# Padded, wider token tiles and a new order of VectorE's work in a fused attention and MLP kernel

## The chip, the cores and the metric

One Trainium2 chip, one core. The metric is the device time of one execution in microseconds, lower is better.

## The reference

Sixteen pairs of heads (4 batches x 8 heads, S = 576, D = 64) go through causal attention that is mixed with a linear-attention memory; the result, 2304 tokens of 512, goes through two MLPs without residuals. All in float32; inputs are scaled as in the fragment's last lines.

```python
# attention, per batch and head
scores = where(causal, -1e9, q @ k.T / sqrt(64))
a = exp(scores - max); a /= a.sum(-1) + 1e-9
local = a @ v
q_p = where(q > 0, q, exp(q) - 1) + 1
mem_out = (q_p @ M_prev) / (q_p . z_prev + 1e-6)
g = 1 / (1 + exp(-beta))
x = g * mem_out + (1 - g) * local           # -> (2304, 512)
# MLP 1: w_in (512, 2048), w_out (2048, 512)
h = x @ w_in
g = where(h >= 1, h, where(h <= -1, 0, (h + 1) ** 2 / 4))
x = g @ w_out
# MLP 2: the same shapes
h = x @ w_in2
out = (h * sigmoid(h)) @ w_out2
# inputs: q, k, z_prev, beta x8; v x5.136; M_prev x7.515; w_in x4.283
```

## The kernel before

Every float32 product is made of three matmuls of rounded parts (hi, lo), accumulated in PSUM. The attention stage handles one pair of heads at a time, with the next pair's scores inside the present pair's turns (transposes), and leaves x transposed in the tile X. The MLPs run in six tiles of 384 tokens. For each tile there are 16 steps; a step is `up` (four chunks of 128 of the model width, 12 matmuls of 384 columns) and `down` (12 matmuls of 384 in layer 0, 9 of 512 in layer 1), and `up` runs two steps ahead of `down`. Between the two, VectorE and ScalarE apply the activation and split it (`chain`). The X slices of the next tile are split into xparts during the present tile. GpSimd splits the weights; ScalarE helps for the second MLP's.

Of the kernel before, what the change touches and what calls it, by code (L numbers as in the profile page):

```python
# [17 lines left out]
def build(nc, qT, kT, qN, vN, mN, zN, bN, w_in1, w_out1, w_in2, w_out2, out):  # L18
# [11 lines left out]
    TT = 384  # L30
    TILES = TOK // TT
    SUB = TT // P
# [5 lines left out]
    assert 2 * D == P and PAIRS == KC and TILES % 2 == 0 and TAIL == D and FULL == 4  # L38
# [7 lines left out]
    with ExitStack() as ctx:  # L46
# [7 lines left out]
        X = sb("X", [P, KC, TOK])  # L54
        stage = sb("stage", [P, 3, BANK])
        half_col = sb("half_col", [P, 1])
# [42 lines left out]

        xparts = sb("xparts", [P, 2, 2, KC, TT], F32R)  # L100
        xhi, xlo = xparts[:, :, 0], xparts[:, :, 1]
# [11 lines left out]
        xsum = flat[:, 7 * BANK - CUT:7 * BANK - CUT + S]  # L113

# [29 lines left out]
        b_in, k_in, q_in, z_in = sem("b_in"), sem("k_in"), sem("q_in"), sem("z_in")  # L144
# [29 lines left out]
        LENT = FC - 2  # L174
        w_hi2 = sem("w_hi2")
        act_passed = sem("act_passed")
# [27 lines left out]
        def _(sp):  # L204
            def load_k(p):
                if p:
                    sp.wait_ge(lo_done, 2 * p - 1)
                sp.dma_start(kraw[:], kT[p]).then_inc(k_in, 16)

            def load_q(p):  # L210
                if p:
                    sp.wait_ge(lo_done, 2 * p)
                sp.dma_start(qraw[:], qT[p]).then_inc(q_in, 16)
# [30 lines left out]
            load_q(0)  # L244
            for e in range(2):
                sp.dma_start(braw[e * D:(e + 1) * D], bN[e:e + 1, :].broadcast_to([D, 12])).then_inc(b_in, 16)
            load_n(0)
            load_k(1)
            load_q(1)
# [22 lines left out]
            def store(it, tile, m):  # L272
                slot = (tile * SUB + m) % SLOTS
                if m == 1:
                    sp.wait_ge(acc_dve, it * 2 + DONE1 + tile + 1)
                else:
                    sp.wait_ge(acc_act, it * 4 + DONE1 + tile * 2 + m // 2 + 1)
                sp.dma_start(out[bass.ds(it * (2 * TT) + (tile * SUB + m) * P, P)],
                             ostage[:, slot, :]).then_inc(o_free[slot], 16)

            for slot in range(SLOTS):
                sp.sem_inc(o_free[slot], 16)
            with sp.Fori(0, TILES // 2 - 1) as it:
                for tile in range(2):
                    for m in range(SUB):
                        store(it, tile, m)
            for u in range(2 * SUB - 1):
                store(TILES // 2 - 1, u // SUB, u % SUB)


            sp.wait_ge(acc_act, 2 * TILES + DONE1)
            sp.dma_start(out[TOK - P:TOK, :], stage[:, 0, :]).then_inc(o_last, 16)
            for slot in range(SLOTS):
                sp.wait_ge(o_free[slot], 16 * (1 + TILES * SUB // SLOTS - slot))
# [4 lines left out]
        def _(pool):  # L299
            def split_part(u):  # L300
# [14 lines left out]
            def high_k(p):  # L315
                pool.wait_ge(k_in, 16 * (p + 1))
                if p >= 2:
                    pool.wait_ge(s_full, UNITS * (p - 1))
                nc.gpsimd.tensor_copy(khi[p % 2][:], kraw[:]).then_inc(hi_done, 1)

            def high_q(p):
                pool.wait_ge(q_in, 16 * (p + 1))
                nc.gpsimd.tensor_copy(qhi[p % 2][:], qraw[:]).then_inc(hi_done, 1)
# [102 lines left out]
        def _(act):  # L426

            act.wait_ge(q_in, 16)
# [16 lines left out]
            def split_x(parity, tok, k_):  # L445
                nc.scalar.copy(xhi[:, parity, k_, :], X[:, k_, bass.ds(tok, TT)]).then_inc(xhi_done, 1)

# [39 lines left out]
            phi_part_1(0)  # L487
            for c in range(2):
                exps(0, c)
            phi_part_2(0)  # L490
            for c in range(2, NB):
                exps(0, c)
            for p in range(NPAIR):
# [4 lines left out]
                if made_here < NPAIR:  # L498
                    phi_part_1(made_here)
                empty_main(p, T_M20, 2, 0)  # L500
                if made_here < NPAIR:
                    phi_part_2(made_here)
                if more:
                    exps(p + 1, 0)
                    exps(p + 1, 1)
# [4 lines left out]
                else:  # L510
                    split_x(0, 0, 0)
                    split_x(0, 0, 1)
                empty_tail(p)
                if not more:
                    split_x(0, 0, 2)
                    split_x(0, 0, 3)
# [16 lines left out]
            def chain(layer, it, step):  # L533

                f = step % FC
                n = it * (2 * FC) + N1 * layer + step
                a = act_t[:, f % SLOTS, :]
# [3 lines left out]
                else:  # L541
                    act.wait_ge(h_full, n + 1)
                    act.wait_ge(glo_done, n - 1)
                    nc.scalar.activation(a, ps[:, f % H_BANKS, 0:TT], ACT.Sigmoid).then_inc(a_act, 1)  # L544
                act.wait_ge(h_free, n + H_BANKS + 1)
                act.wait_ge(g_free, n + 1)
                nc.scalar.copy(ghi[:, f % SLOTS, :], a).then_inc(ghi_done, 1)  # L547

            def tile_out(layer, it, tile, final):

                if layer == 0:
                    for d in range(ACCS):

                        act.wait_ge(acc_full, it * (2 * (KC - 1)) + tile * (KC - 1) + d + 1)
                        act.sem_inc(act_passed, 1)
                        nc.scalar.copy(X[:, d, bass.ds(it * (2 * TT) + tile * TT, TT)],
                                       ps[:, 4 + d, 0:TT]).then_inc(acc_act, 1)
                    return
                for m in (0, 2):
                    slot, turn = (tile * SUB + m) % SLOTS, (tile * SUB + m) // SLOTS  # L560

                    if final and m == SUB - 1:
                        act.wait_ge(g_free, 2 * N1 + SLOTS)
                        nc.scalar.copy(stage[:, 0, :], ps[:, 4 + m, :]).then_inc(acc_act, 1)
                        return
                    if m < SUB - 1:
                        act.wait_ge(acc_full, it * (2 * (SUB - 1)) + TILES * (KC - 1) + tile * (SUB - 1) + m + 1)
                    else:
                        act.wait_ge(g_free, it * (2 * FC) + N1 + tile * FC + FC + SLOTS)
                    act.wait_ge(o_free[slot], it * (16 * SUB) + 16 * (turn + 1))  # L570
                    nc.scalar.copy(ostage[:, slot, :], ps[:, 4 + m, :]).then_inc(acc_act, 1)

            def body(layer, it, last):
                for step in range(2 * FC):
                    tile, f = step // FC, step % FC
                    if step + 1 < 2 * FC or not last:
                        chain(layer, it, step + 1)
                    elif layer == 0:
                        chain(1, 0, 0)
                    if 4 <= f < 4 + KC and not (last and tile and layer):  # L580


                        wraps = last and tile
                        if wraps and f == 4:
                            act.wait_ge(acc_dve, TILES * ACCS)
                        split_x((tile + 1) % 2, 0 if wraps else it * (2 * TT) + (tile + 1) * TT, f - 4)
                    if layer == 0 and last and tile and 2 <= f < LENT + 2:

                        act.wait_ge(g_free, SLOTS + (TILES - 1) * FC + f - 1)
                        for part in range(2):  # L590
                            u = 2 * (FC + f - 2) + part
                            landed(act, u)
                            nc.scalar.copy(W[f - 2][:, 2 * part, :], stage[:, u % 3, :]).then_inc(w_hi2, 1)  # L593
                    if f == FC - 1:
                        tile_out(layer, it, tile, last and tile == 1)
# [3 lines left out]
            for layer in range(2):  # L599
                with act.Fori(0, TILES // 2 - 1) as it:  # L600
                    body(layer, it, False)
                body(layer, TILES // 2 - 1, True)
# [3 lines left out]
        def _(dve):  # L606
            nc.vector.memset(turned[:, 0, 0:BANK], 0.0).then_inc(zeros, 1)
            dve.sem_inc(x_free, 1)

            def low_k(p):  # L610
                dve.wait_ge(hi_done, max(1, 2 * p))
                nc.vector.tensor_tensor(klo[p % 2][:], kraw[:], khi[p % 2][:].bitcast(F32),
                                        ALU.subtract).then_inc(lo_done, 1)

            def low_q(p):
# [4 lines left out]
                nc.vector.tensor_tensor(qlo[p % 2][:], qraw[:], qhi[p % 2][:].bitcast(F32),  # L620
# [47 lines left out]
            def split_x(split, parity, tok, k_):  # L668
# [422 lines left out]
```

## Time and profile before

| what | value |
|---|---|
| median of 3 runs | 1017.05 us (1016.93 to 1017.32) |
| profiled execution, its own time | 1017.42 us |
| its span | 1015.6 us |
| TensorE (PE) busy | 1000.6 us, 99% |
| VectorE (DVE) busy | 488.1 us, 48% |
| ScalarE (ACT) busy | 414.2 us, 41% |
| GpSimd (POOL) busy | 271.6 us, 27% |
| mean granted TensorE clock | 0.998 of full speed |
| attention stage | to 211.0 us |
| both MLPs, to the last matmul | 211.0 to 1012.4 us |

The busy time of an engine is the union of its instructions' spans. Matmul spans overlap: one of 384 columns is shown as 0.33 us, while the next starts 0.17 to 0.18 us later. The pace of matmuls is therefore read from their starts, not from their durations. The times of stages are from the chain of waits.

### The profile page before, as it was taken

The numbers are of one execution on the slowest core, as the hardware profiler recorded it, in microseconds if no ns is written. First come the engines' busy times: TensorE is split into PE (matmuls) and PEld (weight loads), VectorE is DVE, ScalarE is ACT, GpSimd is POOL, SyncE is SP. The second block draws the span as 40 slices with busy tenths as digits, with TensorE's granted clock in tenths as the row PEclk, the third lists the DMA queues.
The fourth block names the chain that finished last, engine by engine and source line by source line (L and its number), as shares of the span: only waits on it lengthen the run. The fifth ranks groups of instructions, "written<-read, shape, count | busy, mean of one in ns | idle before, by whom it ended". The sixth has DMA issues, their size and how long they took to land.

```text
span 1015.6 us, 16011 instructions
## 1 busy us (share of the span) xinstructions
PE 1000.6 (99%) x6042; PEld 919.5 (91%) x6042; DVE 488.1 (48%) x1030; ACT 414.2 (41%) x936; POOL 271.6 (27%) x293
## 2 busy tenths in 40 slices
PE   7999999999999999999999999999999999999998
PEld 4777777789999999999999999999999999999997
DVE  5999989856444444444444433323223233232222
ACT  5888888733232332332323553222223232232222
POOL 6999999689300000000000664000000000000000
PEclk9999999999999999999999999999999999999999
DMA  6444545224200000000000441000000000000000
GB/s 185 149 138 138 148 140 156 72 84 115 62 1 2 0 0 0 0 0 1 1 1 1 125 125 53 1 31 2 1 31 0 0 31 0 31 1 1 32 1 32
DMA packets 38395, 47.99 MB, mean 47 GB/s; under 512 B 3264, under 2 KB 21696, under 8 KB 38336
## 3 DMA queue, kind: packets, MB, share of 16 engines
q1 hardware_dynamic: 38336, 47.20, 15.5%
q8 instruction: 37, 0.61, 0.2%
q14 instruction: 22, 0.18, 0.1%
HBM read 42.47 MB, written 4.72 MB: 46 GB/s over the span
## 4 chain that ended last, share of the span: by engine, by line
PE 96%; POOL 1%; ACT 1%; DVE 1%; issue 1%; POOLq 0%; DVEq 0%
PE ps L970 26%; PE ps L969 26%; PE ps L968 26%; PE ps L901 4%; PE ps L846 4%; PE ps L821 3%; PE ps L920 1%; PE ps L833 1%; PE ps L894 1%; PE ps L933 1%; PE ps L871 1%; PE ps L887 1%; PE ps L880 0%; DVE prob L636 0%; PE ps L881 0%
## 5 line engine op out<-in xcount | busy, mean ns | idle before, releaser
L970 PE MATMUL ps<-xparts,W 128*128 128x384 f32 x768 | 257.8, 336 | 0.0
L968 PE MATMUL ps<-xparts,W 128*128 128x384 f32 x768 | 257.6, 335 | 0.0
L969 PE MATMUL ps<-xparts,W 128*128 128x384 f32 x768 | 257.2, 335 | 0.0
L760 DVE TENSOR_TENSOR glo<-act_t,ghi 128x384 fp32r<-128x384 f32 x192 | 112.4, 585 | 220.0 <-ACT ghi L547 220.0
L547 ACT CAST ghi<-act_t 128x384 fp32r<-128x384 f32 x192 | 98.7, 514 | 229.3 <-PE ps L970 209.0
L312 POOL TENSOR_TENSOR W<-stage,W 128x512 fp32r<-128x512 f32 x64 | 86.9, 1366 | 319.1 <-ACT W L593 316.0
L968 PEld LDWEIGHTS ps<-xparts,W 128*128 128x128 f32 x768 | 144.2, 188 | 4.2
L969 PEld LDWEIGHTS ps<-xparts,W 128*128 128x128 f32 x768 | 144.2, 188 | 4.1
L970 PEld LDWEIGHTS ps<-xparts,W 128*128 128x128 f32 x768 | 144.1, 188 | 0.0
L968 PE MATMUL ps<-ghi,W 128*128 128x384 f32 x384 | 128.3, 334 | 0.0
L969 PE MATMUL ps<-glo,W 128*128 128x384 f32 x384 | 128.3, 334 | 0.0
L970 PE MATMUL ps<-ghi,W 128*128 128x384 f32 x384 | 128.3, 334 | 0.0
L540 ACT ACTIVATE act_t<-act_t,half_col 128x384 f32<-128x384 f32 x96 | 59.2, 617 | 167.9 <-DVE act_t L752 167.9
L970 PE MATMUL ps<-W,ghi 128*128 128x512 f32 x288 | 113.9, 396 | 0.0
L969 PE MATMUL ps<-W,ghi 128*128 128x512 f32 x288 | 113.7, 395 | 0.0
L758 DVE TENSOR_TENSOR act_t<-ps,act_t 128x384 f32<-128x384 f32 x96 | 53.5, 557 | 123.1 <-ACT act_t L544 123.1
L968 PE MATMUL ps<-W,glo 128*128 128x512 f32 x288 | 111.9, 389 | 0.0
L544 ACT ACTIVATE act_t<-ps 128x384 f32<-128x384 f32 x96 | 47.2, 492 | 117.6 <-PE ps L970 117.6
L754 DVE TENSOR_TENSOR act_t<-ps,act_t 128x384 f32<-128x384 f32 x96 | 53.6, 558 | 65.8 <-ACT act_t L540 65.8
L752 DVE TENSOR_SCALAR act_t<-ps 128x384 f32<-128x384 f32 x96 | 53.3, 556 | 54.5 <-PE ps L970 54.5
L452 ACT ACTIVATE prob<-prob,negmax 128x128 f32<-128x128 f32 (+3 forms) x128 | 70.9, 558 | 6.1 <-DVE negmax L636 6.1
L968 PEld LDWEIGHTS ps<-ghi,W 128*128 128x128 f32 x384 | 72.1, 188 | 0.0
(106 smaller groups left out, 1366.0 us busy)
## 6 DMA issues: line engine op xcount, KB each, us to landing
stage<-in_moe_w_in SPq DMA_DIRECT2D x32, 256.0 KB, 2.9
stage<-in_moe_w_out SPq DMA_DIRECT2D x32, 256.0 KB, 2.7
qraw<-in_qT SPq DMA_DIRECT2D x16, 320.0 KB, 3.4
vn<-in_vN SPq DMA_DIRECT2D x16, 320.0 KB, 4.9
kraw<-in_kT SPq DMA_DIRECT2D x16, 288.0 KB, 2.8
qn<-in_qN SPq DMA_DIRECT2D x16, 288.0 KB, 5.0
zb<-in_zN SPq DMA_DIRECT2D x32, 144.0 KB, 3.7
out_x<-ostage SPq DMA_DIRECT2D x17, 256.0 KB, 2.0
```

What stands on the lines that cost most here:

```text
L312: nc.gpsimd.tensor_tensor(W[f][:, 2 * half + 1, :], stage[:, u % 3, :], W[f][:, 2 * half, :].bitcast(F32), ALU.subtract).then_inc(w_split, 1)
L452: nc.scalar.activation(a, a, ACT.Exp, bias=negmax[:, p % 2, c:c + 1], scale=-1.0, accum_out=rowsum[:, p % 2, c:c + 1]).then_inc(exp_done, 1)
L540: nc.scalar.activation(a, a, ACT.Square, bias=half_col[:], scale=0.5).then_inc(a_act, 1)
L544: nc.scalar.activation(a, ps[:, f % H_BANKS, 0:TT], ACT.Sigmoid).then_inc(a_act, 1)
L547: nc.scalar.copy(ghi[:, f % SLOTS, :], a).then_inc(ghi_done, 1)
L752: nc.vector.tensor_scalar(a, h, -1.0, 1.0, ALU.max, ALU.min).then_inc(a_dve, 1)
L754: nc.vector.tensor_tensor(a, h, a, ALU.max).then_inc(h_free, 1)
L758: nc.vector.tensor_tensor(a, h, a, ALU.mult).then_inc(h_free, 1)
L760: nc.vector.tensor_tensor(glo[:, f % SLOTS, :], a, ghi[:, f % SLOTS, :].bitcast(F32), ALU.subtract).then_inc(glo_done, 1)
L968: nc.tensor.matmul(dst, w_lo_, x_hi_, start=first, stop=False)
L969: nc.tensor.matmul(dst, w_hi_, x_lo_, start=False, stop=False)
L970: return nc.tensor.matmul(dst, w_hi_, x_hi_, start=False, stop=last)
```

## The change

- Tiles of 512 tokens: four of 512 and one of 256, instead of six of 384. The loops of the MLPs are unrolled in full.
- The lo part of x is written over X itself, whose chunks get a stride of 2560 instead of 2304 elements (the padding). The hi part has a tile of its own.
- ScalarE no longer takes part in splitting the second MLP's weights.
- The raw k and q of pair 1 have buffers of their own (in probT) and are loaded right behind those of pair 0. VectorE splits k of pair 1 before the maxima of pair 0 and q of pair 1 after the fourth of them. In later pairs the first two row steps come before `to_x`.
- The first tile's x is split inside the last two pairs, and TensorE runs `up(0, 0, 0)` and `up(0, 0, 1)` inside the last pair.
- The warm-up matmuls have 256 columns instead of 512.
- In layer 1 VectorE empties two of a tile's four blocks, where it emptied one of three; in the last tile each engine empties one.

The core of the diff:

```diff
-    TT = 384
-    TILES = TOK // TT
-    SUB = TT // P
+    TT = 512
+    T0 = list(range(0, TOK, TT))
+    TN = [min(TT, TOK - t0) for t0 in T0]
+    TILES = len(T0)
+
+    PAD = -TOK % BANK
+
+    SPLIT_AT = [(4, 5, 6, 7), (2, 6, 10, 13)]
...
+        own = ExitStack()
+        X = sb("X", [P, KC, TOK + PAD], where=own)
+        own.close()
+        xlo = sb("xlo", [P, KC, TOK + PAD], F32R)
...
-        xparts = sb("xparts", [P, 2, 2, KC, TT], F32R)
-        xhi, xlo = xparts[:, :, 0], xparts[:, :, 1]
+        xhi = sb("xhi", [P, 2, KC, TT], F32R)
...
+        def k_raw(p):
+            return probT[:, 0, 0, :] if p == 1 else kraw[:]
+
+        def q_raw(p):
+            return probT[:, 1].rearrange("p j s -> p (j s)")[:, 0:MAIN + P] if p == 1 else qraw[:]
...
                 if layer == 1 and half == 0:
-                    pool.wait_ge(g_free, SLOTS + (TILES - 1) * FC + f + 1)
+                    pool.wait_ge(g_free, (TILES - 1) * FC + f + 1)
                 landed(pool, u)
-                if layer == 1 and f < LENT:
-                    pool.wait_ge(w_hi2, 2 * f + half + 1)
-                else:
-                    nc.gpsimd.tensor_copy(W[f][:, 2 * half, :], stage[:, u % 3, :]).then_inc(w_hi, 1)
-                    pool.wait_ge(w_hi, u + 1 if layer == 0 else u + 1 - 2 * LENT)
+                nc.gpsimd.tensor_copy(W[f][:, 2 * half, :], stage[:, u % 3, :]).then_inc(w_hi, 1)
+                pool.wait_ge(w_hi, u + 1)
...
-            phi_part_1(0)
             for c in range(2):
                 exps(0, c)
+            phi_part_1(0)
+            for c in range(2, 4):
+                exps(0, c)
             phi_part_2(0)
-            for c in range(2, NB):
+            for c in range(4, NB):
                 exps(0, c)
+            act.wait_ge(lo_done, 4)
...
                 if made_here < NPAIR:
                     phi_part_1(made_here)
+                else:
+                    if more:
+                        act.wait_ge(lo_done, 2 * NPAIR)
+                    split_x(0, 0, 2 * (p + 2 - NPAIR))
                 empty_main(p, T_M20, 2, 0)
                 if made_here < NPAIR:
                     phi_part_2(made_here)
+                else:
+                    split_x(0, 0, 2 * (p + 2 - NPAIR) + 1)
                 if more:
...
+            low_k(1)
+            dve.wait_ge(made, 6)
+            for c in range(4):
+                maximum(0, c)
+            low_q(1)
+            for c in range(4, NB):
+                maximum(0, c)
             dve.wait_ge(gate_exp, 1)
             nc.vector.tensor_scalar(gate[:, 1, :], gate[:, 0, :], 1.0, None, ALU.add).then_inc(gate_step, 1)
             dve.wait_ge(gate_step, 1)
             nc.vector.reciprocal(gate[:, 0, :], gate[:, 1, :]).then_inc(gate_step, 1)
             dve.wait_ge(gate_step, 2)
             nc.vector.tensor_scalar(local[:], gate[:, 0, 0:2 * PAIRS], -1.0, 1.0, ALU.mult, ALU.add).then_inc(gate_step, 1)
-            dve.wait_ge(made, 6)
-            for c in range(6):
-                maximum(0, c)
-            low_k(1)
-            for c in range(6, NB):
-                maximum(0, c)
-            low_q(1)
             dve.wait_ge(made, 14)
             for p in range(NPAIR):
                 more, more2 = p + 1 < NPAIR, p + 2 < NPAIR
                 if p:
+                    rows(p, 0)
+                    rows(p, 1)
                     to_x(p - 1)
-                empty_second(p)
-                if p == 0:
-                    for step in range(2):
-                        norms(0, step)
-                rows(p, 0)
-                rows(p, 1)
+                    empty_second(p)
+                else:
+                    empty_second(0)
+                    norms(0, 0)
+                    norms(0, 1)
+                    rows(0, 0)
+                    rows(0, 1)
                 if more:
                     for c in range(4):
                         maximum(p + 1, c)
+                if not more:
+                    split_x(0, 0, 2)
+                    split_x(0, 0, 3)
                 rows(p, 2)
                 rows(p, 3)
                 if more:
...
                     maximum(p + 1, 8)
                 if more2:
                     low_q(p + 2)
+                elif more:
+
+                    dve.sem_inc(h_free, H_BANKS)
+                    split_x(0, 0, 0)
+                    split_x(0, 0, 1)
                 if more:
                     for step in range(2):
                         norms(p + 1, step)
-            dve.sem_inc(h_free, H_BANKS)
-            for k_ in range(KC):
-                split_x(k_, 0, 0, k_)
             to_x(NPAIR - 1)
...
+            def up(layer, tile, f):
+                t, cols = TILES * layer + tile, slice(0, TN[tile])
+                tok = slice(T0[tile], T0[tile] + TN[tile])
+                pe.wait_ge(w_split, (layer * FC + f + 1) * 2)
+                if f == 0:
+                    pe.wait_ge(xlo_done, (t + 1) * KC)
+                pe.wait_ge(h_free, t * FC + f + 1)
+                for k_ in range(KC):
+                    last = three(ps[:, f % H_BANKS, cols], W[f][:, 0, k_ * P:(k_ + 1) * P],
+                                 W[f][:, 1, k_ * P:(k_ + 1) * P], xhi[:, t % 2, k_, cols], xlo[:, k_, tok],
+                                 k_ == 0, k_ == KC - 1)
+                last.then_inc(h_full, 1)
+
 
             pe.wait_ge(zeros, 1)
             for _i in range(WARM):
-                nc.tensor.matmul(ps[:, 7, :], turned[:, 0, 0:P], turned[:, 0, 0:BANK], start=True, stop=True)
+                nc.tensor.matmul(ps[:, 7, 0:2 * P], turned[:, 0, 0:P], turned[:, 0, 0:2 * P], start=True, stop=True)
             for s in range(FULL):
                 score(0, s)
             score_tail(0, 0)
...
                 if p == 0:
                     turn_corner(p)
                 turn_one(p, T_M30, 3, 0)
+                if not more:
+                    up(0, 0, 0)
                 turn_one(p, T_M21, 2, 1)
                 if more:
                     score_tail(p + 1, 0)
...
                 turn_tail(p)
                 if more:
                     score_tail(p + 1, 1)
+                else:
+                    up(0, 0, 1)
...
+            def second_down(tile, f):
+                slot, blocks = f % SLOTS, TN[tile] // P
+                pe.wait_ge(glo_done, (TILES + tile) * FC + f + 1)
+                for m in range(blocks):
+                    if f == 0:
+                        if tile == 0 and m == 0:
+                            pe.wait_ge(acc_act, DONE1)
+                            pe.wait_ge(acc_dve, DONE1)
+                        if tile:
+                            pe.wait_ge(acc_dve if m % 2 else acc_act, DONE1 + 2 * (tile - 1) + m // 2 + 1)
+                    last = three(ps[:, 4 + m, :], ghi[:, slot, m * P:(m + 1) * P], glo[:, slot, m * P:(m + 1) * P],
+                                 W[f][:, 2, :], W[f][:, 3, :], f == 0, f == FC - 1)
+                    if f == FC - 1 and m < blocks - 1:
+                        last.then_inc(acc_full, 1)
+                last.then_inc(g_free, 1)
+
+
+            steps = [(layer, tile, f) for layer in range(2) for tile in range(TILES) for f in range(FC)]
+            AHEAD = 2
+            for n, (layer, tile, f) in enumerate(steps):
+                if n + AHEAD < len(steps):
+                    up(*steps[n + AHEAD])
                 if layer == 0:
+                    first_down(tile, f)
+                else:
+                    second_down(tile, f)
```

## Rows read from the trace of the kernel before

**Rows 1.** Timeline, TensorE and VectorE, head: start us, us, instructions, idle before
```profile
1.47 7.27 PE L933 MATMUL ps<-turned 128*128 128x512 f32 x10 [1.47 <-DVE turned L607]
...
5.25 0.84 DVE L620 TENSOR_TENSOR qlo<-qraw,qhi 128x640 fp32r<-128x640 f32 x1
...
17.10 0.40 PE L821 MATMUL ps<-khi,qlo 64*128 64x128 f32 x2 [3.82 <-DVE qlo L620]
```

**Rows 2.** Chain of waits, last pair: start us, us, what
```profile
205.38 0.93 ACT xparts L446 x2
...
211.02 0.38 PE ps L968
```

**Rows 3.** Timeline, TensorE, second MLP
```profile
830.20 0.39 PE L968 MATMUL ps<-W,glo 128*128 128x512 f32 x1
...
832.28 0.33 PE L968 MATMUL ps<-xparts,W 128*128 128x384 f32 x1
...
834.39 0.39 PE L968 MATMUL ps<-W,glo 128*128 128x512 f32 x1
```

More of the change, by code:

```diff
@@ L530, in _, with chain @@
                     phi_part_2(2)
[L533 to L537, printed above, removed]
+            def chain(layer, tile, f):
+                n = (TILES * layer + tile) * FC + f
+                a = act_t[:, f % SLOTS, 0:TN[tile]]
                 if layer == 0:
@@ L543, in chain @@
                     act.wait_ge(glo_done, n - 1)
-                    nc.scalar.activation(a, ps[:, f % H_BANKS, 0:TT], ACT.Sigmoid).then_inc(a_act, 1)
+                    nc.scalar.activation(a, ps[:, f % H_BANKS, 0:TN[tile]], ACT.Sigmoid).then_inc(a_act, 1)
                 act.wait_ge(h_free, n + H_BANKS + 1)
[L546 to L557, printed above, removed]
+                if n >= SLOTS:
+                    act.wait_ge(g_free, n + 1 - SLOTS)
@@ new lines, in chain, with first_out, second_out @@
+                nc.scalar.copy(ghi[:, f % SLOTS, 0:TN[tile]], a).then_inc(ghi_done, 1)
+            def first_out(tile):
+                for d in range(ACCS):
+                    act.wait_ge(acc_full, tile * (KC - 1) + d + 1)
+                    nc.scalar.copy(X[:, d, T0[tile]:T0[tile] + TN[tile]], ps[:, 4 + d, 0:TN[tile]]).then_inc(acc_act, 1)
+            def second_out(tile):
+                if tile == TILES - 1:
+                    act.wait_ge(g_free, 2 * TILES * FC)
+                    nc.scalar.copy(stage[:, 0, :], ps[:, 5, :]).then_inc(acc_act, 1)
@@ L570, in tile_out @@
[L570 to L595, printed above, removed]
@@ L599, in _ @@
             for layer in range(2):
-                with act.Fori(0, TILES // 2 - 1) as it:
-                    body(layer, it, False)
-                body(layer, TILES // 2 - 1, True)
+                for tile in range(TILES):
+                    last = tile == TILES - 1
+                    for f in range(FC):
+                        if f + 1 < FC:
+                            chain(layer, tile, f + 1)
+                        elif not last:
+                            chain(layer, tile + 1, 0)
+                        elif layer == 0:
+                            chain(1, 0, 0)
+                        if f in SPLIT_AT[last] and not (last and layer):
+                            k_ = SPLIT_AT[last].index(f)
+                            if last and k_ == 0:
+                                act.wait_ge(acc_dve, ACCS * 2)
+                            split_x(layer + last, (tile + 1) % TILES, k_)
+                    if layer == 0:
+                        first_out(tile)
+                    else:
+                        second_out(tile)
         @block.vector
         def _(dve):
-            nc.vector.memset(turned[:, 0, 0:BANK], 0.0).then_inc(zeros, 1)
+            nc.vector.memset(turned[:, 0, 0:2 * P], 0.0).then_inc(zeros, 1)
             dve.sem_inc(x_free, 1)
@@ L782, in body, with first_out @@
[L782 to L796 removed]
+            def first_out(tile):
+                for d in range(ACCS, KC):
+                    if d < KC - 1:
+                        dve.wait_ge(acc_full, tile * (KC - 1) + d + 1)
+                    else:
+                        dve.wait_ge(g_free, tile * FC + FC)
+                    nc.vector.tensor_scalar(X[:, d, T0[tile]:T0[tile] + TN[tile]], ps[:, 4 + d, 0:TN[tile]], 1.0, None,
+                                            ALU.mult).then_inc(acc_dve, 1)
@@ new lines, in second_out @@
+            def second_out(tile):
+                for m in ((0,) if tile == TILES - 1 else (1, 3)):
+                    u = T0[tile] // P + m
+                    if m < 3:
+                        dve.wait_ge(acc_full, TILES * (KC - 1) + tile * (KC - 1) + m + 1)
+                    else:
+                        dve.wait_ge(g_free, (TILES + tile) * FC + FC)
+                    if u >= SLOTS:
+                        dve.wait_ge(o_free[u % SLOTS], 16 * (u // SLOTS))
+                    nc.vector.tensor_copy(ostage[:, u % SLOTS, :], ps[:, 4 + m, :]).then_inc(acc_dve, 1)
@@ L800, in _ @@
             for layer in range(2):
-                with dve.Fori(0, TILES // 2 - 1) as it:
-                    body(layer, it, False)
-                body(layer, TILES // 2 - 1, True)
+                for tile in range(TILES):
+                    last = tile == TILES - 1
+                    for f in range(FC):
+                        if f + 1 < FC:
+                            chain(layer, tile, f + 1)
+                        elif not last:
+                            chain(layer, tile + 1, 0)
+                        elif layer == 0:
+                            chain(1, 0, 0)
+                        if f in SPLIT_AT[last] and not (last and layer):
+                            k_ = SPLIT_AT[last].index(f)
+                            if last and k_ == 0:
+                                dve.wait_ge(acc_act, ACCS * 2)
+                            split_x(layer + last, (tile + 1) % TILES, k_)
+                    if layer == 0:
+                        first_out(tile)
+                    else:
+                        second_out(tile)
         @block.tensor
@@ L1018, in _, with first_down @@
-            AHEAD = 2
-            def body(layer, it, last):
-                for step in range(2 * FC):
-                    if step + AHEAD < 2 * FC or not last:
-                        up(layer, it, step + AHEAD)
-                    elif layer == 0:
-                        up(1, 0, step + AHEAD - 2 * FC)
-                    down(layer, it, step)
-            pe.sem_inc(g_free, SLOTS)
-            for step in range(AHEAD):
-                up(0, 0, step)
-            for layer in range(2):
-                with pe.Fori(0, TILES // 2 - 1) as it:
-                    body(layer, it, False)
-                body(layer, TILES // 2 - 1, True)
+            def first_down(tile, f):
+                slot, cols = f % SLOTS, slice(0, TN[tile])
+                pe.wait_ge(glo_done, tile * FC + f + 1)
+                for d in range(KC):
+                    if f == 0:
+                        pe.wait_ge(acc_act if d < ACCS else acc_dve, tile * ACCS + d % ACCS + 1)
+                    last = three(ps[:, 4 + d, cols], W[f][:, 2, d * P:(d + 1) * P], W[f][:, 3, d * P:(d + 1) * P],
+                                 ghi[:, slot, cols], glo[:, slot, cols], f == 0, f == FC - 1)
+                    if f == FC - 1 and d < KC - 1:
+                        last.then_inc(acc_full, 1)
+                last.then_inc(g_free, 1)
```

192 lines of the change are left out of this document (56 added, 136 removed).

## The prediction

> TensorE bounds both stages, so only its idle time and the pace of its matmuls can change the end.
>
> Head. The five warm-up matmuls hold TensorE until about 8.7 us, while the first qlo is finished at 5.25 + 0.84 = 6.1; at half their width they end near 5.7. The scores of pair 1 then wait 3.82 us for VectorE, until 17.10 [rows 1]. With both raw loads early and the two splits not behind all nine maxima, I expect them 3 us sooner. Some of that is lost again because GpSimd and ScalarE pace pairs 0 to 2: 2.5 us gained. Later pairs run back to back on TensorE, every 12.05 us, and I expect nothing there.
>
> Last pair. TensorE waits about 1.5 us, mostly for ScalarE, before the MLP begins at 211.0 [rows 2]; two MLP steps fill that. But VectorE starts their chain only behind the last to_x, so the first `down` step may wait about as long: 0.5 us gained.
>
> MLP, 211.0 to 1012.4. The column count is the same. Twelve 384-wide matmuls take 2.11 us, 0.458 ns a column; nine 512-wide ones take 2.08 us, 0.451 [rows 3]. All 1.77 million columns at 0.451 make 798.7 us, 2.7 less than before. In the kernel's last steps, without `up` between, 512-wide ones take only 0.229 us (estimated limit 7 us gained); I take 4. The 256-wide tile should keep that pace, since 288-wide score matmuls follow each other at 0.13 us. The unrolled loops add no wait I can see.
>
> Sum: 2.5 + 0.5 + 4 = 7 us, so 1010.0 us, range 1004.5 to 1014.5. Faster by over 0.2% 0.86, same 0.08, slower 0.06.
>
> The strongest way to the other side: 512-wide reads of x from its large tile run slower, as some of the 384-wide ones now do at 0.18; 10 ns on each of 1536 such matmuls adds 15 us and gives about 1021 us.

## The result and the profile after

| what | before | after |
|---|---|---|
| median | 1017.05 us | 1011.79 us (5 runs, 1011.52 to 1012.92) |
| ratio to before | | 0.9956, 95% interval 0.9944 to 0.9968 |
| profiled execution, its span | 1017.42, 1015.6 us | 1012.92, 1011.1 us |
| TensorE busy | 1000.6 us | 989.5 us |
| VectorE busy | 488.1 us | 481.2 us |
| ScalarE busy | 414.2 us | 382.6 us |
| GpSimd busy | 271.6 us | 292.2 us |
| mean granted TensorE clock | 0.998 | 0.994 |

The change makes the kernel 5.3 us faster. The profiled execution is the longest of the five after the change; why its head is longer than in other executions is said below.

**The head.** TensorE's timeline of the changed kernel, the lines that answer to [rows 1]: start us, us, instructions, and in brackets the idle time before.

```profile
1.19 4.63 PE L949 MATMUL ps<-turned 128*128 128x256 f32 x10 [1.19 <-DVE turned L599]
6.21 0.41 PE L819 MATMUL ps<-khi,qlo 64*128 64x128 f32 x2 [0.38 <-DVE qlo L612]
...
12.34 0.33 PE L819 MATMUL ps<-khi,qlo 64*128 64x128 f32 x2 [0.70 <-DVE negmax L628]
```

The first scores start at 6.2 instead of 8.7 us and those of pair 1 at 12.3 instead of 17.1. Of these 4.8 us half is lost again further on: the values of pair 2 (the products of the probabilities and v) start at 49.67 instead of 52.10 us. From there each pair takes 12.05 us, as before.

Part of that loss is the clock. In this execution TensorE's granted clock is 0.83 between 30 and 40 us (stretch, length, TensorE busy, granted clock, DMA share, GB/s):

```profile
30.00:40.00 10.00, 9.82 (x71) 0.83 0.44 125
```

Nine of the kernels below leave the head as it is. Eight of their traces have a clock of 1.00 there, and their pair 2 starts between 48.03 and 48.77 us; the ninth has 0.83 too, and 49.88 us. The kernel before had 1.00. So the head gains 2.4 us in this execution and 3.3 to 4.1 us in those eight.

**The MLPs.** TensorE's timeline of the changed kernel in the second MLP, to be held against [rows 3].

```profile
830.22 0.39 PE L930 MATMUL ps<-W,ghi 128*128 128x512 f32 x1
...
832.03 0.39 PE L929 MATMUL ps<-xhi,W 128*128 128x512 f32 x1
...
834.75 0.39 PE L929 MATMUL ps<-W,glo 128*128 128x512 f32 x1
...
837.47 0.39 PE L929 MATMUL ps<-xhi,W 128*128 128x512 f32 x1
```

From the first row to the last there are 32 intervals in 7.25 us, 0.2266 us each; before, the nine 512-wide matmuls of a step came every 0.231. In the 256-wide tile the starts are 0.12 us apart, wherever TensorE does not wait. TensorE's timeline of the kernel before, in its first MLP, where all matmuls have 384 columns:

```profile
400.36 0.33 PE L968 MATMUL ps<-ghi,W 128*128 128x384 f32 x1
...
402.27 0.33 PE L970 MATMUL ps<-ghi,W 128*128 128x384 f32 x1
```

Eleven intervals in 1.91 us are 0.1735 us each. From 256 to 384 and from 384 to 512 columns the interval grows by 0.053 to 0.054 us, 0.417 ns a column; what is left over at each width is 13 ns a matmul.

**New waits.** The waits of TensorE in the changed kernel: engine and line, what ended the wait, us in total, times, longest us.

```profile
PE ps L929 <- DVE glo L758: 4.9, 4, 2.4
PE ps L929 <- POOL W L317: 2.7, 1, 2.7
...
PE ps L929 <- issue: 1.3, 1, 1.3
```

L929 is a matmul of either MLP product (`up` or `down`); the kernel before had no wait in its MLPs. The longest wait for glo is at the very first `down`. VectorE's timeline there, and TensorE's row behind it:

```profile
214.35 0.76 DVE L681 TENSOR_TENSOR X<-ps,turned 128x576 f32<-128x576 f32 x1 [8.15 <-PE ps L899]
215.02 0.68 DVE L751 TENSOR_SCALAR act_t<-ps 128x512 f32<-128x512 f32 x1
216.50 0.69 DVE L753 TENSOR_TENSOR act_t<-ps,act_t 128x512 f32<-128x512 f32 x1 [0.79 <-ACT act_t L547]
217.87 1.73 DVE L758 TENSOR_TENSOR glo<-act_t,ghi 128x512 fp32r<-128x512 f32 x1 [0.68 <-ACT ghi L555]
```

```profile
219.66 0.50 PE L929 MATMUL ps<-ghi,W 128*128 128x512 f32 x1 [2.37 <-DVE glo L758]
```

GpSimd was subtracting a block of weights (1.26 us from 217.79 us) beside that last row of VectorE, which takes 0.69 us elsewhere. VectorE had stood idle for 8.15 us with the first step's sums ready in PSUM, because `to_x` (L681) stands ahead of the chain in its order. The other waits, 5.2 us, lie at the end of the first MLP's 256-wide tile. VectorE there:

```profile
603.84 1.54 DVE L758 TENSOR_TENSOR glo<-act_t,ghi 128x256 fp32r<-128x256 f32 x1 [0.47 <-ACT ghi L555]
605.31 0.41 DVE L751 TENSOR_SCALAR act_t<-ps 128x256 f32<-128x256 f32 x1
606.29 0.42 DVE L753 TENSOR_TENSOR act_t<-ps,act_t 128x256 f32<-128x256 f32 x1 [0.57 <-ACT act_t L547]
607.19 0.86 DVE L758 TENSOR_TENSOR glo<-act_t,ghi 128x256 fp32r<-128x256 f32 x1 [0.47 <-ACT ghi L555]
607.98 1.74 DVE L663 TENSOR_TENSOR xlo<-X,xhi 128x512 fp32r<-128x512 f32 x1
609.64 0.41 DVE L751 TENSOR_SCALAR act_t<-ps 128x256 f32<-128x256 f32 x1
```

A step takes TensorE 24 x 0.12 = 2.9 us, but VectorE's steps (the starts of L751) follow each other on average every 3.36 us between 575.07 and 605.31. Undisturbed, with a glo of 0.42 us, the step from 575.07 would end at 577.38, after 2.3 us; the step of a 512-wide tile, where TensorE takes 5.4, ends 3.5 us behind its start:

```profile
395.42 0.69 DVE L751 TENSOR_SCALAR act_t<-ps 128x512 f32<-128x512 f32 x1
396.90 0.69 DVE L753 TENSOR_TENSOR act_t<-ps,act_t 128x512 f32<-128x512 f32 x1 [0.79 <-ACT act_t L547]
398.28 0.69 DVE L758 TENSOR_TENSOR glo<-act_t,ghi 128x512 fp32r<-128x512 f32 x1 [0.69 <-ACT ghi L555]
```

What GpSimd did beside the glo of 603.84 and that of 607.19:

```profile
603.81 1.29 POOL L317 TENSOR_TENSOR W<-stage,W 128x512 fp32r<-128x512 f32 x1
607.17 0.61 POOL L315 CAST W<-stage 128x512 fp32r<-128x512 f32 x1
```

The `xlo` of 1.74 us is the last split of x for the second MLP; it ends at 609.72, and TensorE's first matmul of that MLP starts at 609.82. The waits name GpSimd there, but its first weight blocks for that MLP were split from 565.82 us on; the end of VectorE's split is what fits. Behind the wait the clock is down. A window of the changed kernel: stretch, length, busy us (instructions) of TensorE, its weight load, VectorE, ScalarE and GpSimd, then the granted clock, the DMA engines' share and GB/s.

```profile
600.00:620.00 20.00, 16.04 (x94) 14.03 (x93) 10.86 (x15) 7.45 (x15) 19.28 (x20) 0.91 0.46 131
```

And its chain of waits, where 512-wide matmuls take 0.43 us instead of 0.23:

```profile
612.10 0.43 PE ps L929
612.53 0.43 PE ps L930
612.95 0.43 PE ps L931
```

### The profile page after: what moved, and what is told of

Its sections match the earlier page's. It is cut to its first block, busy times and chain, and to the rows that moved or that the text cites. A ratio compares the mean times of both kernels' runs of the same rounds, so it can differ in the third digit from the quotient of the medians.

```text
span 1011.1 us, 14061 instructions
## 1 busy us (share of the span) xinstructions
PE 989.5 (98%) x5466; PEld 823.1 (81%) x5466; DVE 481.2 (48%) x943; ACT 382.6 (38%) x831; POOL 292.2 (29%) x321
## 4 chain that ended last, share of the span: by engine, by line
PE 91%; DVE 5%; ACT 2%; issue 1%; POOL 1%; DMA 0%; SPq 0%; POOLq 0%
PE ps L929 25%; PE ps L930 25%; PE ps L931 25%; PE ps L899 4%; PE ps L844 4%; PE ps L819 3%; DVE glo L758 2%; PE ps L918 1%; PE ps L831 1%; PE ps L892 1%; ACT act_t L547 1%; PE ps L869 1%; PE ps L885 1%; DVE act_t L753 1%; ACT ghi L555 1%
## 5 line engine op out<-in xcount | busy, mean ns | idle before, releaser
L929 PE MATMUL ps<-xhi,W 128*128 128x512 f32 (+1 forms) x640 | 236.4, 369 | 4.0 <-POOL W L317 2.7
L930 PE MATMUL ps<-xlo,W 128*128 128x512 f32 (+1 forms) x640 | 236.1, 369 | 0.0
L931 PE MATMUL ps<-xhi,W 128*128 128x512 f32 (+1 forms) x640 | 235.9, 369 | 0.0
L758 DVE TENSOR_TENSOR glo<-act_t,ghi 128x512 fp32r<-128x512 f32 (+1 forms) x160 | 119.5, 747 | 224.3 <-ACT ghi L555 224.3
L555 ACT CAST ghi<-act_t 128x512 fp32r<-128x512 f32 (+1 forms) x160 | 92.5, 578 | 235.8 <-PE ps L931 213.8
L929 PEld LDWEIGHTS ps<-xhi,W 128*128 128x128 f32 x640 | 120.9, 189 | 25.3 <-POOL W L317 2.9
L930 PEld LDWEIGHTS ps<-xlo,W 128*128 128x128 f32 x640 | 121.0, 189 | 20.6
L931 PEld LDWEIGHTS ps<-xhi,W 128*128 128x128 f32 x640 | 121.0, 189 | 20.2
L547 ACT ACTIVATE act_t<-act_t,half_col 128x512 f32<-128x512 f32 (+1 forms) x80 | 54.5, 681 | 188.6 <-DVE act_t L751 188.6
L929 PE MATMUL ps<-ghi,W 128*128 128x512 f32 (+1 forms) x320 | 118.4, 370 | 5.0 <-DVE glo L758 4.9
L930 PE MATMUL ps<-glo,W 128*128 128x512 f32 (+1 forms) x320 | 117.7, 368 | 0.0
L931 PE MATMUL ps<-ghi,W 128*128 128x512 f32 (+1 forms) x320 | 117.7, 368 | 0.0
L929 PE MATMUL ps<-W,glo 128*128 128x512 f32 x288 | 112.3, 390 | 0.0
L756 DVE TENSOR_TENSOR act_t<-ps,act_t 128x512 f32<-128x512 f32 (+1 forms) x80 | 51.0, 637 | 113.5 <-ACT act_t L551 113.4
L753 DVE TENSOR_TENSOR act_t<-ps,act_t 128x512 f32<-128x512 f32 (+1 forms) x80 | 51.0, 638 | 59.8 <-ACT act_t L547 59.8
L751 DVE TENSOR_SCALAR act_t<-ps 128x512 f32<-128x512 f32 (+1 forms) x80 | 50.7, 633 | 54.7 <-PE ps L931 54.6
L929 PEld LDWEIGHTS ps<-ghi,W 128*128 128x128 f32 x320 | 60.2, 188 | 16.5 <-DVE glo L758 6.4
```

The costliest lines, as they stand in the source:

```text
L547: nc.scalar.activation(a, a, ACT.Square, bias=half_col[:], scale=0.5).then_inc(a_act, 1)
L555: nc.scalar.copy(ghi[:, f % SLOTS, 0:TN[tile]], a).then_inc(ghi_done, 1)
L751: nc.vector.tensor_scalar(a, h, -1.0, 1.0, ALU.max, ALU.min).then_inc(a_dve, 1)
L753: nc.vector.tensor_tensor(a, h, a, ALU.max).then_inc(h_free, 1)
L756: nc.vector.tensor_tensor(a, h, a, ALU.mult).then_inc(h_free, 1)
L758: nc.vector.tensor_tensor(glo[:, f % SLOTS, 0:TN[tile]], a, ghi[:, f % SLOTS, 0:TN[tile]].bitcast(F32), ALU.subtract).then_inc(glo_done, 1)
```

## The experiments

All are edits of the changed kernel. A median is to be held against the changed kernel's 1011.79 us.

### Six tiles of 384 again

```diff
-    T0 = list(range(0, TOK, TT))
-    TN = [min(TT, TOK - t0) for t0 in T0]
+    TN = [384, 384, 384, 384, 384, 384]
+    T0 = [sum(TN[:i]) for i in range(len(TN))]
```

The emptying of the second MLP's blocks is counted from TN, even blocks on ScalarE and odd ones on VectorE.

> The changed kernel with six tiles of 384 tokens again; all buffers, the padding, the unrolled loops and the last pair stay. Theory (the width sets the pace: each matmul carries a fixed cost, so that 384 columns cost about 0.452 ns each and 512 about 0.443, while the 256-wide tile brings new waits at the end of the first MLP): the MLP's matmuls take about 10 us more, the waits of 7 us in that tile and behind it go, so 1014 to 1017 us, with 0.172 to 0.174 us from one 384-wide matmul to the next. Rival (the new layout of x sets the pace, not the width): the 384-wide ones follow each other every 0.170 us or less and the kernel is faster than the changed one, 1004 to 1008 us.

Measured: 1016.40 us, 4.6 more (ratio to the kernel before 0.9995, interval 0.9986 to 1.0004). The 384-wide matmuls start 0.173 us apart, as before the change:

```profile
400.56 0.33 PE L931 MATMUL ps<-xhi,W 128*128 128x384 f32 x1
...
402.12 0.33 PE L931 MATMUL ps<-xhi,W 128*128 128x384 f32 x1
```

Nine in 1.56 us. The width sets the pace; the layout of x does not. Nor do the unrolled loops, which this kernel keeps: from the first MLP matmul to the last, its MLPs take 1010.5 - 211.5 + 4.2 (the two steps in the pair) = 803.2 us with 1.5 us of waiting for glo, against 801.4 in the kernel before. In the second MLP, where this kernel mixes 384-wide `up` with 512-wide `down`, the 512-wide matmuls again take 0.231 us, as before the change.

### No padding

```diff
-    PAD = -TOK % BANK
+    PAD = 0
         xlo = sb("xlo", [P, KC, TOK + PAD], F32R)
+        gap = sb("gap", [P, KC, -TOK % BANK])
```

> The changed kernel with the stride of X's chunks at 2304 elements instead of 2560, and the 4 KB saved left empty, so that all other buffers keep their places. Theory (the padding does nothing; the width is what counts): within 1 us of the changed kernel, 1011.8 us. Rival (512-wide reads of x that do not start on a multiple of 512 elements are slow): of the up matmuls that read xlo three of four chunks are off such a multiple, 10 ns on each of 384 of them is 4 us, on all that read xlo 5 us: 1016 us or more.

Measured: 1012.00 us, no difference that shows: its runs reach from 1011.71 to 1013.51 us. The padding does nothing here.

### Both steps behind the last pair

```diff
                 turn_one(p, T_M30, 3, 0)
-                if not more:
-                    up(0, 0, 0)
...
-                else:
-                    up(0, 0, 1)
...
             AHEAD = 2
+            for f in range(AHEAD):
+                up(0, 0, f)
```

> The changed kernel with up(0, 0, 0) and up(0, 0, 1) behind the last pair again; x is still split inside the last two pairs. Theory (the two steps fill about 2 us of waits in the last pair, but the first down then waits 2.4 us for the chain that VectorE starts only behind to_x): no wait before the first down, more idle time in the last pair, and the same time within 1 us, 1011 to 1013 us. Rival (the fill is a net gain): 1014 us or more.

Measured: 1009.44 us, 2.35 less. Both theories are wrong: the fill is neither worth its price nor neutral. The wait before the first `down` is gone, and the last pair had little to fill. From the end of the values of pair 14 (196.64) to the first MLP matmul (207.66) this kernel takes 11.0 us; in the changed kernel the same stretch, 198.10 to 214.38, takes 16.3 us, and holds 24 matmuls of 0.2266 us, 5.4 us. So only 0.2 us of waits was filled, since `up(0, 0, 0)` brings a wait of its own, 1.27 us. The profile names nothing that ended it, but VectorE's last split of x before it ends at 201.58 us:

```profile
200.89 0.69 DVE L663 TENSOR_TENSOR xlo<-X,xhi 128x512 fp32r<-128x512 f32 x1 [0.59 <-ACT xhi L452]
201.69 0.47 PE L929 MATMUL ps<-xhi,W 128*128 128x512 f32 x1 [1.27 <-issue]
```

### The warm-up 512 wide again

```diff
-                nc.tensor.matmul(ps[:, 7, 0:2 * P], turned[:, 0, 0:P], turned[:, 0, 0:2 * P], start=True, stop=True)
+                nc.tensor.matmul(ps[:, 7, :], turned[:, 0, 0:P], turned[:, 0, 0:BANK], start=True, stop=True)
```

> The changed kernel with warm-up matmuls of 512 columns again. Theory (the warm-up held the head back): the first scores start at 8.7 instead of 6.2 us, everything behind them shifts by 1.5 to 2.5 us, so 1013.3 to 1014.3 us. Rival (the head is paced by GpSimd and by the loads, and the warm-up is hidden under them): the values of pair 2 start at 49.7 us as now and the time stays at 1011.8 us.

Measured: 1013.85 us, 2.06 more. In its trace the first scores start at 7.59 us, not at 8.7, and the values of pair 2 at 49.21, with the clock at 1.00 from 30 to 40 us. Against the eight traces of the unchanged head with that clock (48.03 to 48.77 us) the head is only 0.4 to 1.2 us later. The rest of the difference in this profiled execution (1014.27 us) lies elsewhere: behind the same wait of 2.37 us before the first `down` the clock has fallen here, and the intervals of ten matmuls are 1.7 us longer in sum, which did not happen in the changed kernel's trace. TensorE in the window 213 to 225 us (columns as above), first in the changed kernel, then in this one:

```profile
213.00:225.00 12.00, 9.63 (x55) 1.00 0.27 75
213.00:225.00 12.00, 9.63 (x44) 0.86 0.29 87
```

So the 2.06 us is not the price of the head alone. How often the clock falls there in the executions without a profile can't be seen.

### VectorE's old order

```diff
-            low_k(1)
             dve.wait_ge(made, 6)
-            for c in range(4):
+            for c in range(6):
                 maximum(0, c)
-            low_q(1)
-            for c in range(4, NB):
+            low_k(1)
+            for c in range(6, NB):
                 maximum(0, c)
+            low_q(1)
...
                 if p:
-                    rows(p, 0)
-                    rows(p, 1)
                     to_x(p - 1)
-                    empty_second(p)
+                empty_second(p)
...
+                rows(p, 0)
+                rows(p, 1)
```

The gate's three steps stand first again too.

> The changed kernel with VectorE's order of before: the gate's three steps first, the split of k of pair 1 behind six maxima and that of q behind all nine, and in later pairs to_x and empty_second ahead of the row steps. The early loads and the narrow warm-up stay. Theory (the order matters in the head alone, and less than the warm-up, whose undoing cost 2.05 us): the scores of pair 1 start 1 to 2 us later, the pairs behind them still take 12.05 us each, 1012.8 to 1013.8 us. Rival (the order is what brought the head its gain): 1014.5 us or more. Second rival (the order shortens every pair): pairs take more than 12.1 us and the time is above 1015 us.

Measured: 1014.06 us, 2.3 more, with runs from 1012.38 to 1015.23. The scores of pair 1 start at 13.91 instead of 12.34 us, behind a wait for qlo, and the pairs take 12.05 us each, so the order works in the head alone. It is worth less than the 2.3 us, though: the values of pair 2 start at 49.25 us, 0.5 to 1.2 us behind the eight traces of the unchanged head with the same clock of 1.00, and behind the wait before the first `down` the clock has fallen in this trace too, which again adds 1.7 us:

```profile
213.00:225.00 12.00, 9.63 (x46) 0.86 0.30 83
```

### ScalarE splits weights again

```diff
-                nc.gpsimd.tensor_copy(W[f][:, 2 * half, :], stage[:, u % 3, :]).then_inc(w_hi, 1)
-                pool.wait_ge(w_hi, u + 1)
+                if layer == 1 and f < LENT:
+                    pool.wait_ge(w_hi2, 2 * f + half + 1)
...
+                        if layer == 0 and last and 2 <= f < LENT + 2:
+                            act.wait_ge(g_free, (TILES - 1) * FC + f - 1)
+                            for part in range(2):
+                                u = 2 * (FC + f - 2) + part
+                                landed(act, u)
+                                nc.scalar.copy(W[f - 2][:, 2 * part, :], stage[:, u % 3, :]).then_inc(w_hi2, 1)
```

> The changed kernel, with ScalarE making the hi parts of the second MLP's first 14 weight blocks in the last tile of the first MLP, as before the change. Theory (the waits in the 256-wide tile come from a chain of VectorE and ScalarE that is longer than TensorE's 2.8 us a step, and the help only moves work onto ScalarE, which is part of the chain): the waits stay, 1011 to 1013.5 us. Rival (GpSimd's doubled load is what slows VectorE's glo and xlo there and so makes the waits): the waits of 5.2 us in and behind that tile shrink to under 2 and the time falls to 1006 to 1009 us.

Measured: 1011.55 us, the same. VectorE's glo does get faster (seven of them between 575 and 600 us take 0.42 to 0.67 us, median 0.43; in the changed kernel eight take 0.87 to 1.57, median 1.20), and the chain still does not keep up, since ScalarE is late. The chain is not too long in itself, as I had supposed (undisturbed it is 2.3 us against TensorE's 2.9): here ScalarE stretches it, before it was VectorE's glo. VectorE in this kernel, at a place where it waits:

```profile
590.37 0.42 DVE L764 TENSOR_TENSOR act_t<-ps,act_t 128x256 f32<-128x256 f32 x1 [1.88 <-ACT act_t L552]
591.26 0.42 DVE L769 TENSOR_TENSOR glo<-act_t,ghi 128x256 fp32r<-128x256 f32 x1 [0.47 <-ACT ghi L560]
```

and what ScalarE did in the 1.88 us, waiting in order for a weight block to land:

```profile
589.30 0.62 ACT L601 CAST W<-stage 128x512 fp32r<-128x512 f32 x1 [1.22 <-DMA stage<-in_moe_w_out]
589.83 0.50 ACT L552 ACTIVATE act_t<-act_t,half_col 128x256 f32<-128x256 f32 x1
```

### The narrow tile second

```diff
+    TN = [512, 256, 512, 512, 512]
+    T0 = [sum(TN[:i]) for i in range(len(TN))]
...
-                        if f in SPLIT_AT[last] and not (last and layer):
+                        if f in SPLIT_AT[TN[tile] == 2 * P] and not (last and layer):
```

The blocks are counted as in the first experiment.

> The changed kernel with the 256-wide tile as the second of the five instead of the last, so that GpSimd splits no weights while it runs and the first MLP ends with a 512-wide tile. Theory (the narrow tile only costs where it meets the splitting of the weights and of x for the second MLP; there it costs 5.2 us of waits and about 2 us of matmuls at half clock behind them): 5 to 7 us less than the changed kernel, 1004.8 to 1006.8 us, and TensorE waits for no glo in the narrow tile. Rival (the chain is too long for a 256-wide tile wherever it stands): the waits move with it, 1009.5 us or more.

Measured: 1006.38 us, 5.4 less. Of the waits of TensorE in the MLPs only the one before the first `down` is left:

```profile
PE ps L931 <- DVE glo L768: 2.4, 1, 2.4
```

In this execution the clock is down behind that wait, in the window that holds it (stretch, length, TensorE busy, granted clock, DMA share, GB/s):

```profile
213.00:225.00 12.00, 9.63 (x39) 0.86 0.28 88
```

The seven intervals behind it are 0.59 us once and 0.43 six times, together 1.6 us more than at full clock. In the changed kernel's own trace the same wait left the clock at 1.00 (window 213 to 225 us). So this median still holds a loss that the changed kernel's trace has not, and 5.4 us is the least that the move gives.

### The first chain inside the last pair

```diff
                 empty_tail(p)
+                if not more:
+                    chain(0, 0, 0)
                 empty_rest(p)
...
+            chain(0, 0, 0)
             to_x(NPAIR - 1)
...
+                        if tile == 0 and d == 0:
+                            pe.wait_ge(ev_act, len(BY_ACT) * NPAIR)
+                            pe.wait_ge(x_free, NPAIR + 1)
```

The first two additions are ScalarE's and VectorE's, the third is in `first_down`.

> The changed kernel with the activation chain of the first MLP step ahead of the last to_x on VectorE and behind the tail's emptying on ScalarE, so that it runs inside the last pair too. Theory (the two steps inside the last pair cost 2.4 us because the first down waits for this chain): that wait of 2.4 us goes, 1009 to 1010 us, as with both steps behind the pair (1009.44 us). Rival (they cost because they delay the turns of the last pair): the wait goes but the pair grows, 1011 us or more.

Measured: 1009.43 us, 2.4 less; the wait before the first `down` is gone.

### Putting them together

Narrow tile second and the early chain:

> The changed kernel with the 256-wide tile second and the first step's chain inside the last pair. Theory (the two losses are independent: 5.4 us at the end of the first MLP, 2.4 us before the first down): 1003.5 to 1004.5 us. Rival (removing one uncovers the other's wait elsewhere): 1005.5 us or more.

Measured: 1002.12 us (ratio to the kernel before 0.9851, interval 0.9836 to 0.9866), 1.4 less than the lower end I gave. The profiled execution with the narrow tile second alone lost 1.6 us to a fallen clock behind its wait, and this kernel has no such wait. Against the early chain alone (1009.43 us) the move of the narrow tile gives 7.3 us here, where no wait before the first `down` stands in the way.

Narrow tile second, one step inside the last pair:

```diff
                 if more:
                     score_tail(p + 1, 1)
                 else:
-                    up(0, 0, 1)
+                    up(0, 0, 0)
...
             AHEAD = 2
+            up(0, 0, 1)
```

> The 256-wide tile second, and only up(0, 0, 0) inside the last pair, behind the turns of the tail, where TensorE waits 0.7 us for GpSimd; up(0, 0, 1) behind the pair, the chains as in the changed kernel. Theory (one step fills that wait and its chain, started behind to_x, is done before the first down): no wait before the first down and 0.3 to 0.9 us less than with both steps behind the pair. Rival (inside the last pair nothing is to be had): the same as with both behind it within 0.3 us.

Measured: 1001.46 us (ratio 0.9847, interval 0.9833 to 0.9860), the lowest median of all; its runs (1001.18 to 1002.59) overlap with those of the kernel before it (1001.86 to 1002.37). TensorE has no wait in its MLPs, and the last row of its timeline is

```profile
994.86 0.39 PE L933 MATMUL ps<-W,ghi 128*128 128x512 f32 x1
```

Narrow tile second, both steps behind the pair:

> The 256-wide tile second and both steps behind the last pair, no MLP work inside it. Theory (the two losses add up): 1003.5 to 1004.5 us. Rival (they do not): 1005.5 us or more.

Measured: 1002.94 us (ratio 0.9856, interval 0.9841 to 0.9871). That is 0.6 us below the range that I gave, and 6.5 us less than with both steps behind the pair and the narrow tile last (1009.44 us). Its runs reach from 1001.84 to 1003.82, so the 1.5 us between it and the one before, where I expected 0.3 to 0.9, is no more than likely; its trace is the one with a clock of 0.83 from 30 to 40 us and pair 2 at 49.88 us.

## Why the prediction was right, and where it was not

I had forecast 1010.0 us with a range of 1004.5 to 1014.5, faster; measured were 1011.79 us against 1017.05, 5.3 us less. The direction and the total hold. The main cause is the width of the tiles: with six tiles of 384 in the otherwise changed kernel the time is 1016.40 us, 4.6 us more. But the sum of terms that led to the forecast was 2.5 us for the head, 0.5 for the last pair and 4 for the MLP's pace, with nothing for new waits. Only the first was near; that the total came out is partly luck.

**The head: forecast 2.5 us; it gave 2.4 in the profiled execution and more in others.** I had read from the timelines that the warm-up holds TensorE 2.6 us longer than the first qlo (the lo part of q) needs, and that pair 1 waits 3.8 us for VectorE. The first scores now start at 6.2 instead of 8.7 us, pair 1's at 12.3 instead of 17.1, and the values of pair 2 (its products of probabilities and v) at 49.67 instead of 52.10 us. In this execution the granted clock was 0.83 between 30 and 40 us; in eight other traces with the same head it was 1.00 and pair 2 starts at 48.03 to 48.77 us, 3.3 to 4.1 us earlier than before the change. What the parts are worth is less clear than the times suggest. With the warm-up alone put back to 512 columns the kernel takes 1013.85 us (2.06 more), with VectorE's old order alone 1014.06 (2.3 more). But in those two traces pair 2 starts only 0.4 to 1.2 us later than in the eight, at 49.21 and 49.25 us, and both lost 1.7 us elsewhere, to a clock that fell behind the wait before the first `down`. The early loads of pair 1 were not undone by themselves. That later pairs gain nothing was right: 12.05 us each with either order.

**The MLP's pace: forecast 4 us; it gave 13.5.** I took 0.451 ns a column for every matmul from one step that mixes two widths, and called 7 us the limit, from 0.229 us a 512-wide matmul. (That price for all 1.77 million columns makes 791.4 us, 10 less than before the change, so the limit was worked out too low as well.) Measured where a stretch has one width only, the interval is 13 ns + 0.417 ns a column at all three: 0.120 us at 256, 0.1735 at 384, 0.2266 at 512. The kernel before has 4320 MLP matmuls (3456 of 384, 864 of 512), the changed one 3744 (3168 of 512, 576 of 256) for the same columns; 576 fewer at 13 ns are 7.5 us. The rest came from the kernel before, whose second MLP mixed both widths in a step: twelve 384-wide and nine 512-wide matmuls take 4.19 us, where the two paces give 4.12, and over the intervals of all 96 such steps the difference is 6.4 us. Together that is 13.9 us. The MLPs took 801.4 us before. In the version with the narrow tile second and one step in the last pair, which has no waits there, TensorE's last matmul ends at 994.86 + 0.39 = 995.25 us, so they take 995.25 - 210.05 + 2.72 = 787.9 us, 13.5 less (the 2.72 us is the step that lies in the pair).

That it is the mixing, and not the old layout, has two more witnesses. With 384-wide tiles in the changed kernel, where the same steps mix the same widths, the 512-wide matmuls take 0.231 us again. And in the changed kernel itself the 512-wide matmuls of the narrow tile's second MLP, which stand between 256-wide ones, take 0.231 us on average, those that stand between wide ones 0.227. Why they are slower next to another width stays open.

**The wait behind the last pair: forecast a gain of 0.5 us, it was a loss of about 2.4.** I expected two steps to fill 1.5 us of waits and the first `down` to wait about as long. With both steps put behind the pair the kernel takes 1009.44 us, 2.35 less. The wait before `down` is 2.37 us, because VectorE's chain (0.68 + 0.69 + 0.69 us alone, and ScalarE's parts between) starts only behind `to_x`, and its last part took 1.73 us beside GpSimd's splitting of weights. And the steps filled only 0.2 us of the pair's waits, since the first one itself waited 1.27 us, until the splits of x were done. With the chain moved ahead of `to_x` the wait is gone and the kernel takes 1009.43 us, which settles the cause.

**The narrow tile: forecast no wait; it cost 5.4 to 7.3 us.** I had looked only at whether TensorE can run 256-wide matmuls at the same pace, and it nearly can. What I left out is the chain between VectorE and ScalarE that each step needs. A step takes TensorE 2.9 us there, and VectorE's steps came every 3.36 us. VectorE's last instruction of a step, which makes glo (the lo part of the activation), takes 0.42 us when undisturbed at that width, and the step about 2.3; here it took 0.86 to 1.57 us beside GpSimd's splitting of the second MLP's weights, and the splits of a 512-wide x 1.09 to 1.78 instead of 0.68. TensorE waited 5.2 us in and behind this tile, and its clock fell: a window of 20 us had a granted clock of 0.91, and the slow matmuls behind the last wait cost 1.7 us. With the narrow tile second, where GpSimd splits nothing, the kernel takes 1006.38 us, 5.4 less; the same move gave 7.3 us on top of the early chain (1009.43 to 1002.12) and 6.5 with both steps behind the pair (1009.44 to 1002.94). Those two have no wait before the first `down`, while the trace of the first still lost 1.6 us to a fallen clock behind that wait. That taking a part of GpSimd's work away is not enough was shown by giving ScalarE the hi parts of the weights again: glo was back at 0.42 us for the most part, but ScalarE then waited in order for weight blocks to land, and the time stayed at 1011.55 us.

In this tile only instructions of VectorE that read both operands from SBUF were stretched; those beside them that read one from PSUM stayed at 0.42 us. By the Trainium skill (page "SBUF — State Buffer", section "SBUF: two separate sides") a VectorE instruction with two SBUF inputs and a GpSimd instruction that reads SBUF exclude each other for a whole instruction on a shared pair of ports. The trace agrees: a glo that started at 587.39 us beside a GpSimd subtraction of 1.27 us from 587.38 us took 1.53 us, and so ended 0.27 us behind it.

**The strongest way to the other side** was that 512-wide reads of x from the large tile are slow. They are not: the changed kernel takes 0.227 us for either operand, and without the padding 1012.00 us. The price that I gave it does not come out either: 15 us on top of the forecast is about 1025 us, not 1021, and of the 1536 matmuls only the 512 that use the lo part read the large tile.

So about 13.5 us gained in matmuls and 2.4 in the head were reduced by about 11 us that the change brings with it: 2.4 us before the first `down`, 5.2 in and behind the narrow tile, 1.7 of half clock, and the rest in single slower matmuls around these waits. The forecast had the MLP's gain too small by 9.5 us and left out a loss of nearly the same size.

## What to carry to other kernels

When a tile becomes wider, look at the remainder. Here 256 columns instead of 512 shorten TensorE's step from 5.4 to 2.9 us, but the undisturbed chain of VectorE and ScalarE only from about 3.5 to 2.3, so the room between them shrinks from 1.9 to 0.6 us, while one GpSimd subtraction beside the chain added up to 1.1 us. Put the narrow tile where the other engines have nothing else to do; moving it from the last to the second place gave 5.4 to 7.3 us. Work pulled into another stage's gaps is worth only what its consumers can use: move its follow-up steps along with it, or leave it; here either gave 2.4 us, and with the narrow tile moved and one step in the pair the kernel takes 1001.46 us instead of 1011.79. Take a matmul's price per column from two widths in like surroundings, not from one mixed step. And when an edit costs 2 us in the total, find them in its trace: for both edits of the head most of the difference there lay 170 us further on, in a fallen clock.

## What the hardware showed that I had not expected

- Back-to-back matmuls with new weights each time cost 13 ns + 0.417 ns a column here (0.120, 0.1735 and 0.2266 us for 256, 384 and 512 columns). The Trainium skill ("TensorE: Matmul & The Clock Gate", section "Wait — 56ns, not 53.3ns?") has a fixed cost of about 2.5 ns over the columns; the measured 13 ns stands for this kernel.
- Steps that mix 384 and 512 columns took 0.07 us more than the sum of their parts, in the kernel before and again with 384-wide tiles in the changed one. Next to 256-wide matmuls the 512-wide ones took 0.231 us too, instead of 0.2266.
- The same wait of 2.37 us before the first `down` left TensorE at the full 2.4 GHz level in two traces (the changed kernel and the one without padding) and dropped it to 1.2 GHz in four others (granted clock 0.86 instead of 1.00 between 213 and 225 us), at a cost of 1.6 to 1.7 us. In the head the clock fell between 30 and 40 us in two of ten traces with the same instructions there (granted 0.83), and pair 2 came about 1 us later. Differences of 1 to 2 us between kernels like these can be the clock and not the edit.
